# Rotation and early MLP units in the attention's end gap, output steps between score tiles, and no loops

## What was changed

1. `GAP` = 2: behind the attention's last turns, ahead of `x_low` of pair 3, VectorE rotates heads 0 and 1 of the next batch; the MLP keeps six heads, from unit 1 to unit 13. ScalarE's two roundings move ahead of `x_high`. SP issues their loads as soon as pair 2's values have been read; the next batch's two V loads move behind the moves of heads 6 and 7.
2. `EARLY` = 4: TensorE does two of the four chunks of units 0 to 3 ahead of the last values, their third chunk behind them, and the last one once x of pair 3 is there.
3. Output steps 13, 14 and 15 stand between score tiles 1, 2, 3 and 4 of the next batch.
4. VectorE's turns of tiles 0 and 1 move into `first_maxima`, each behind the normalisation of its group; ScalarE copies y after four exps instead of two. Waits that stood at the MLP's end move to the turns that overwrite that memory, or go.
5. The loops over the batches are written out on all five engines.

```diff
--- before.py
+++ after.py
@@ -36,7 +36,8 @@
     AHEAD = FULL + 2
     NB = S // 32
     BEHIND = 4
-    EARLY = 2
+    GAP = 2
+    EARLY = 4
     CHUNKS = [(0, 4), (4, 8), (8, 12), (12, 15), (15, NB)]
 
     ctx = ExitStack()
@@ -283,6 +284,11 @@
                         move_k(b, j - 3)
                     if not starting and j == 6:
                         store_y(b - 1, 0)
+                    if not starting and j == H - 1:
+                        load_v(b, 0)
+                    if not starting and j == H:
+                        values_read(b - 1, 3)
+                        load_v(b, 1)
                     if starting and j == 5:
                         sp.dma_start(taps[:, :, :], conv_w).then_inc(consts_in, 16)
                     if starting and j == 6:
@@ -306,13 +312,10 @@
                     store_y(b, 1)
                     return
                 values_read(b, 2)
-                load_v(b + 1, 0)
-                values_read(b, 3)
-                load_v(b + 1, 1)
                 prepare(b + 1)
                 store_y(b, 1)
 
-            with sp.Fori(0, B - 1) as b:
+            for b in range(B - 1):
                 batch(b, False)
             batch(B - 1, True)
             sp.wait_ge(y_stored, 16 * 2 * B)
@@ -410,10 +413,13 @@
                                 times_v(b, pair, chunk)
 
             def last_values(b):
+                for n in range(EARLY):
+                    early_hidden(b, n)
                 for chunk in range(len(CHUNKS)):
                     times_v(b, PAIRS - 1, chunk)
+                pe.wait_ge(x_split, b * PAIRS + (PAIRS - 1))
                 for n in range(EARLY):
-                    early_hidden(b, n)
+                    hidden_tile(b, n, range(KD - 2, KD - 1))
 
             def gated_mlp(b, last):
                 pe.wait_ge(x_split, b * PAIRS + PAIRS)
@@ -422,12 +428,12 @@
                         hidden_tile(b, n, range(KD) if n >= EARLY else range(KD - 1, KD))
                     if n >= LAG:
                         output_step(b, n - LAG)
-                    if not last and UNITS <= n < UNITS + 2:
-
-                        pe.wait_ge(gated, b * UNITS + (UNITS - 2 if n == UNITS else UNITS))
+                    if not last and n >= UNITS:
+                        if n < UNITS + 2:
+                            pe.wait_ge(gated, b * UNITS + (UNITS - 2 if n == UNITS else UNITS))
                         score(b + 1, *FIRST_TILES[n - UNITS])
                 if not last:
-                    for tile in FIRST_TILES[2:]:
+                    for tile in FIRST_TILES[LAG:]:
                         score(b + 1, *tile)
                     pe.wait_ge(y_copied, 2 * b + 2)
 
@@ -435,16 +441,16 @@
 
                 pe.wait_ge(exps, b * N_SCORES + N_SCORES - (n < 2))
                 if n == 0:
-                    pe.wait_ge(x_split, b * PAIRS + (PAIRS - 1))
+                    pe.wait_ge(x_split, b * PAIRS + (PAIRS - 2))
                     pe.wait_ge(padded, 2)
                     pe.wait_ge(w_split, H)
-                hidden_tile(b, n, range(KD - 1))
+                hidden_tile(b, n, range(KD - 2))
 
             pe.wait_ge(kl_zeroed, 2)
             for tile in FIRST_TILES:
                 score(0, *tile)
             attention(0)
-            with pe.Fori(0, B - 1) as b:
+            for b in range(B - 1):
                 last_values(b)
                 gated_mlp(b, False)
                 attention(b + 1)
@@ -534,17 +540,15 @@
                         load_table(ACT.Exp)
                     if n >= 2:
                         u_high(b, n - 2)
-                    if not last and n % 2 == 1 and 3 <= n <= 2 * H + 1:
-                        rope_high(b + 1, n // 2 - 1)
+                    if not last and n % 2 == 1 and 3 <= n <= 2 * (H - GAP) + 1:
+                        rope_high(b + 1, GAP + n // 2 - 1)
                 if not last:
-                    for tile in FIRST_TILES[:2]:
+                    for tile in FIRST_TILES[:4]:
                         exp_tile(b + 1, *tile)
                 copy_y(b, 1)
                 if not last:
-                    for tile in FIRST_TILES[2:-1]:
+                    for tile in FIRST_TILES[4:-1]:
                         exp_tile(b + 1, *tile)
-                    act.wait_ge(y_stored, (2 * b + 2) * 16)
-                    act.wait_ge(rope_lo, (b + 1) * H + H)
 
             def weights_high(h):
                 raw, hi, _, loaded = weight_chunk(h)
@@ -559,7 +563,9 @@
             act.wait_ge(consts_in, N_CONSTS)
             act.wait_ge(rope_lo, H)
             attention(0, True)
-            with act.Fori(0, B - 1) as b:
+            for b in range(B - 1):
+                for j in range(GAP):
+                    rope_high(b + 1, j)
                 x_high(b, PAIRS - 1)
                 gated_mlp(b, False)
                 attention(b + 1, False)
@@ -629,6 +635,10 @@
                 dve.wait_ge(*tile_normed(b, pair, i))
                 if pair > 0 and i == FULL + 1:
                     dve.wait_ge(pv_done, b * PAIRS + pair)
+                if b > 0 and t == FULL + 1:
+                    dve.wait_ge(y_step, b * UNITS)
+                if b > 0 and t == TILES:
+                    dve.wait_ge(y_stored, 2 * b * 16)
                 nc.vector.transpose(turned[:, turned_slot(pair, i), :], p_tile(pair, i)).then_inc(turned_done, 1)
 
             def x_low(b, pair):
@@ -652,8 +662,6 @@
                                         ALU.mult).then_inc(gated, 1)
 
             def attention(b):
-                turn(b, 0)
-                turn(b, 1)
                 for t in range(AHEAD, N_SCORES + BEHIND):
                     if t < N_SCORES:
                         max_tile(b, *tile_at(t))
@@ -681,19 +689,17 @@
                         apply_gate(b, n - 1)
                     if n < UNITS:
                         tap(b, n, 2, tap1, tap2)
-                    if not last and n % 2 == 0 and 2 <= n <= 2 * H:
-                        rope_add(b + 1, n // 2 - 1)
-                    if not last and n % 2 == 1 and 3 <= n <= 2 * H + 1:
-                        rope_low(b + 1, n // 2 - 1)
-                    if not last and n % 2 == 1 and n // 2 < H:
-                        times_cos(b + 1, n // 2)
-                        times_sin(b + 1, n // 2)
+                    if not last and n % 2 == 0 and 2 <= n <= 2 * (H - GAP):
+                        rope_add(b + 1, GAP + n // 2 - 1)
+                    if not last and n % 2 == 1 and 3 <= n <= 2 * (H - GAP) + 1:
+                        rope_low(b + 1, GAP + n // 2 - 1)
+                    if not last and n % 2 == 1 and n // 2 < H - GAP:
+                        times_cos(b + 1, GAP + n // 2)
+                        times_sin(b + 1, GAP + n // 2)
                     if not last and n == TAIL_STEP:
                         set_tails(b + 1, 0)
                 if not last:
                     first_maxima(b + 1)
-                    dve.wait_ge(y_step, b * UNITS + UNITS)
-                    dve.wait_ge(y_stored, (2 * b + 2) * 16)
 
             TAIL_STEP = 12
 
@@ -705,10 +711,12 @@
                 reciprocals(b, 0, 0)
                 max_tile(b, 0, 3)
                 normalise_group(b, 0)
+                turn(b, 0)
                 max_tile(b, 0, 4)
                 add_eps(b, 0, 1)
                 reciprocals(b, 0, 1)
                 normalise_group(b, 1)
+                turn(b, 1)
                 max_tile(b, 0, 5)
                 add_eps(b, 0, 2)
                 reciprocals(b, 0, 2)
@@ -736,7 +744,13 @@
             first_maxima(0)
             dve.wait_ge(consts_in, N_CONSTS)
             attention(0)
-            with dve.Fori(0, B - 1) as b:
+            for b in range(B - 1):
+                for j in range(GAP):
+                    times_cos(b + 1, j)
+                    times_sin(b + 1, j)
+                    rope_add(b + 1, j)
+                for j in range(GAP):
+                    rope_low(b + 1, j)
                 x_low(b, PAIRS - 1)
                 gated_mlp(b, False)
                 attention(b + 1)
@@ -798,8 +812,6 @@
                 for n in range(UNITS + 2):
                     if n >= 2:
                         u_low(b, n - 2)
-                if not last:
-                    pool.wait_ge(y_step, b * UNITS + UNITS)
 
             nc.gpsimd.memset(QT[:, :, :].bitcast(F32), 0.0).then_inc(zeroed, 1)
             pool.wait_ge(tables_in, N_TABLES)
@@ -807,7 +819,7 @@
                 times_sin(0, j)
 
             attention(0, True)
-            with pool.Fori(0, B - 1) as b:
+            for b in range(B - 1):
                 gated_mlp(b, False)
                 attention(b + 1, False)
             gated_mlp(B - 1, True)
```

## The computation

```python
q_rot, k_rot = rotate(q), rotate(k)        # x1*cos - x2*sin, x1*sin + x2*cos
scores = scale * q_rot @ k_rot.T
attn = exp(scores - max(scores)); attn = attn / (sum(attn) + 1e-09)
x = (attn @ v) as (batch, position, 8 * 64)
h = relu(x @ w_in)                          # 512 -> 1024
conv = sum over k of conv_w[k] * h[position + k - 1]
y = (h * sigmoid(conv)) @ w_out             # 1024 -> 512
```

## Baseline

| | us |
|---|---|
| median of 3 runs | 574.83 |
| lowest, highest | 572.93, 576.76 |
| profiled execution, its own time | 577.52 |
| its span | 575.7 |
| TensorE busy | 456.1 |
| VectorE busy | 419.3 |
| ScalarE busy | 280.5 |
| GpSimd busy | 202.7 |

### One profiled run, no edit

How to read it: one execution, slowest core, us unless ns; L and a number is a source line. 1 busy time by engine, 2 the same in 40 slices (tenths; PEclk the granted TensorE clock), 3 DMA queues, 4 the chain that set the end, 5 groups by cost and what they waited for, 6 DMA issues and landing times.

```text
span 575.7 us, 17377 instructions
## 1 busy us (share of the span) xinstructions
PE 456.1 (79%) x6784; PEld 407.9 (71%) x6784; DVE 419.3 (73%) x796; ACT 280.5 (49%) x655; POOL 202.7 (35%) x277
## 2 busy tenths in 40 slices
PE   0045777859998699869998699869998698869996
PEld 0034656758998577659998477658998476659996
DVE  6978487727997987837997987836997979845441
ACT  1232555515766453525766453425666445425542
POOL 5312577522331254422331254421431244421221
PEclk9999979779999597979999597889999789889999
DMA  6888322025567011225567011224567102200011
GB/s 205 232 246 248 143 84 84 3 85 202 150 194 183 15 47 42 84 88 193 158 177 189 27 37 51 83 89 170 167 175 181 52 2 85 84 4 1 2 42 42
DMA packets 24368, 62.56 MB, mean 109 GB/s; under 512 B 3296, under 2 KB 7392, under 8 KB 21984
## 3 DMA queue, kind: packets, MB, share of 16 engines
q1 hardware_dynamic: 24288, 61.43, 34.3%
HBM read 42.55 MB, written 4.72 MB: 82 GB/s over the span
## 4 chain that ended last, share of the span: by engine, by line
PE 51%; DVE 18%; issue 12%; DMA 7%; POOL 4%; ACT 4%; SPq 2%; DVEq 0%; POOLq 0%; ACTq 0%
PE banks L366 15%; PE banks L338 6%; DVE neg_max L607 5%; PE banks L398 4%; PE banks L400 4%; PE banks L399 4%; PE banks L382 4%; PE banks L384 4%; PE banks L383 4%; DVE turned L632 3%; PE banks L339 3%; DVE conv L643 3%; DMA Q<-K 2%; DMA xs<-qk_swapped_dram 2%; DVE xs L592 2%
## 5 line engine op out<-in xcount | busy, mean ns | idle before, releaser
L472 ACT ACTIVATE P<-banks,neg_max 128x576 f32<-128x576 f32 x144 | 106.8, 742 | 134.3 <-DVE neg_max L607 133.2
L338 PE MATMUL banks<-K,Q 128*128 128x288 f32 x256 | 98.0, 393 | 76.1 <-ACT P L472 42.1
L607 DVE TENSOR_REDUCE neg_max<-banks 128x1 f32<-128x576 f32 x144 | 106.5, 742 | 42.0 <-PE banks L339 33.6
L338 PEld LDWEIGHTS banks<-K,Q 128*128 128x128 f32 x256 | 58.3, 228 | 104.6 <-ACT P L472 56.8
L761 POOL TENSOR_SCALAR P<-P,recip 128x576 f32<-128x576 f32 x124 | 91.9, 752 | 103.3 <-DVE recip L624 103.3
L366 PE MATMUL banks<-turned,V 32*64 32x128 f32 (+1 forms) x4608 | 109.9, 322 | 21.6 <-DVE turned L632 20.4
L765 POOL TENSOR_TENSOR u_lo<-u,u_hi 128x288 fp32r<-128x288 f32 x64 | 61.9, 968 | 173.8 <-ACT u_hi L505 173.8
L366 PEld LDWEIGHTS banks<-turned,V 32*64 32x64 f32 x4608 | 90.3, 146 | 33.9 <-issue 29.2
L632 DVE STREAM_TRANSPOSE turned<-P 128x576 f32<-128x576 f32 x144 | 109.0, 761 | 3.2 <-PE banks L366 3.1
L643 DVE SCALAR_TENSOR_TENSOR conv<-banks,taps,conv 128x288 f32<-128x288 f32 x128 | 65.8, 514 | 37.7 <-ACT conv L494 37.4
L339 PE MATMUL banks<-KL,Q 128*128 128x288 f32 x256 | 84.3, 340 | 0.0
(11 more groups left out here) (50 smaller groups left out, 620.2 us busy)
## 6 DMA issues: line engine op xcount, KB each, us to landing
V<-v_rows_dram SPq DMA_DIRECT2D x16, 1152.0 KB, 5.1
xc<-qk_dram SPq DMA_DIRECT2D x28, 288.0 KB, 2.9
xs<-qk_swapped_dram SPq DMA_DIRECT2D x28, 288.0 KB, 4.2
KL<-Q SPq DMA_DIRECT2D x32, 144.0 KB, 3.8
Q<-K SPq DMA_DIRECT2D x32, 144.0 KB, 3.6
K<-K SPq DMA_DIRECT2D x32, 144.0 KB, 3.0
y_dram<-y_sb SPq DMA_DIRECT2D x8, 576.0 KB, 3.3
wi_raw<-w_in_dram SPq DMA_DIRECT2D x1, 2048.0 KB, 8.0
```

What stands on the lines that cost most here:

```text
L338: nc.tensor.matmul(out, Q[:, h, qc], K[:, h, cols], start=True, stop=False)
L472: nc.scalar.activation(dst, src, ACT.Exp, bias=neg_max[:, c:c + 1], scale=1.0, accum_out=row_sum[:, c:c + 1]).then_inc(exps, 1)
L607: nc.vector.tensor_reduce(out=neg_max[:, c:c + 1], in_=banks[:, 2 * (t % 2):2 * (t % 2) + 2, 0:HALF], axis=AX.XY, op=ALU.max, negate=True) ...
```

## Timing with the edit

Faster: a run takes 1.6% less time than it did.

The changed kernel took 567.61 us (median of four runs, 565.97 to 570.48), the kernel before 575.8 beside it on the same chip (572.93 to 580.98). The ratio is 0.984, with a 95% interval from 0.980 to 0.989: faster by 1.6%, where 2.1% had been forecast (562.6). 567.6 lies outside the forecast's own range (559 to 566) and inside the wider one that takes in the rivals (557 to 568.5). The profiled executions give the same difference: a span of 566.9 us against 575.7, 8.8 us less where the sum said 12.2.

What follows compares the result with a forecast made beforehand. No engine full: VectorE and TensorE trade tiles in attention, a gap follows, and TensorE bounds the MLP from unit 5. Terms -7.0 - 0.6 + 3.6 - 8.2 = -12.2 us; 574.8 - 12.2 = 562.6 us, range 559 to 566.

Steps and rivals of the forecast that it cites:

- the two rivals at 568.4 and 567.1: Last values stay slow, 568.4; attention's start at half clock gives back part of the MLP-end gain, 567.1; chance 0.1 each.
- its own signs of being wrong: Values' blocks staying above 7 us, x waiting for the rotation, or attention longer from maximum 6 to the last turn.
- Early units, -7.0 for the values' blocks: Early MLP matmuls fill TensorE's halt before pair 3's values, so each block runs at 2.4 GHz in 5.8 us: -7.0 us.
- the last values stay slow, or the queue is the limit: Last values' blocks: the 1.4 us halt or the queue limits them, only 1.2 of 7.0 us come, 568.4; chance 0.1.
- The first units, -0.6: MLP's start: first ReLU about 0.15 us sooner after the values, -0.6 us in four batches; TensorE's other saving becomes halts.
- The clock there, +3.6: MLP's start: TensorE's clock falls to 1.2 GHz about when unit 4 starts, 0.9 us lost four times, +3.6 us.
- the clock holds: Rival at the MLP's start: the clock does not fall, the 3.6 us are not paid, 559.0 us; chance 0.2.
- Rotation in the gap, 0: Attention's end: VectorE rotates two heads in 5.6 us before pair 3's x is ready, normally at no cost.
- The MLP's end, -8.2: MLP's end: maximum of score tile 6 starts 2.7 us sooner, three times, -8.2 us.
- No loops, 0: Loops over batches: bodies were fetched again every pass anyway, so straight code costs no more; nothing taken.
- slower by instruction supply: Rival: straight code brings halts for instructions in each of 80 value chunks; half exposed, about 578 us; chance 0.04.
- The attention, 0: Attention: its first 13.7 us at half clock stay; shifting clock falls give +-1 us a batch, either way.

Runs made afterwards that it cites:

- early_undone: Changed kernel with EARLY = 2 and the early units behind the last values again, three chunks each: 568.33 us, ratio 0.984 to the kernel before.
- straight_before: Kernel before the change with only its hardware loops written out: 578.61 us, ratio 1.004 to the kernel before.
- loops_back: Changed kernel with the hardware loops back on all five engines: 572.86 us, ratio 0.993 to the kernel before.
- rotation_undone: Changed kernel with GAP = 0, all eight heads rotated in the MLP again: 571.83 us, ratio 0.993 to the kernel before.
- order_undone: Changed kernel with output steps 13 to 15 ahead of score tiles 2 to 5 again and y copied after two exps: 570.73 us, ratio 0.991.
- late_loads: Changed kernel with the loads of head 2 and all behind it waiting for the end of the last values: 565.05 us, ratio 0.979 to the kernel before.
- padded_code: Changed kernel with 112 more semaphore increments in batch 2's attention and 128 in batch 4's, where TensorE waits: 566.39 us, ratio 0.983.
- turns_undone: Changed kernel with only VectorE's turns of tiles 0 and 1 back at the attention's start: 572.34 us, ratio 0.991 to the kernel before.
- values_twice: Changed kernel with each block of the last pair's values computed twice, to the same result: 607.36 us, ratio 1.055 to the kernel before.
- shifted_code: Changed kernel with 64 more semaphore increments at the start of TensorE's program: 565.77 us, ratio 0.980 to the kernel before.
- only_order: Kernel before with loops written out, the new output and score order and the earlier turns; GAP = 0, old early units: 575.17 us, ratio 0.999.

## Review

### Why the prediction was right, and where it was not

**The sum** said -12.2, the spans say -8.8, the medians -8.2. The direction held, and so did "faster by over 1%"; the forecast's own range of 559 to 566 did not. The measured 567.6 lies next to the two rivals at 568.4 and 567.1, each of which had a chance of 0.1. That the sum came as near as 3.3 us is partly luck: the values' term promised 4.8 us too much and the MLP's end 1.5; against this, the clock's price at the MLP's start was 2.7 too high, and a gain of 0.6 was missing.

By its own signs of being wrong, the blocks failed in two of four batches: 7.94 and 7.08 us stayed above 7. The pair's x did not wait for the rotation, and m6 to the last turn grew by 0.2 us of 178.

**Early units, -7.0 for the values' blocks: wrong.** The clock part of the step was right: 1.00 through all four blocks, 5.4 to 5.9 us of work each. The step that failed is "I take the whole block at 2.4 GHz, 5.8 us", with "This includes the halts of 0.39 us and the like ... which a loop's jump ahead of them may cause". The changed kernel has no jump, and the halts are there. They are TensorE's supply of instructions, 3.7 us for 128 matmuls that take 2.43 at full clock, and they grew from about 1.25 to 5.4 us. The term measured -2.2. By early_undone, whose blocks are 29.3 us, only 1.3 of this belongs to the early units. The rival *the last values stay slow, or the queue is the limit* had the right half in its second clause; I gave it 0.1 because only a row about the clock was weighed against it. The row that should have spoken was in hand: the 0.39 us halt ahead of 72 matmuls, in a block at 0.73 of the clock. It too ended 1.35 us behind the end of a packet of instructions, and a halt for instructions must grow where the matmuls between run faster. Whether the jump had a part in it stays open: straight_before has no halt over 0.2 us in its blocks, but their clock was lower as well (0.63 to 0.72).

**Values behind the last turn: missed, -0.6.** TensorE reacts 0.05 us behind the last turn instead of 0.22 to 0.27. The sum had no term for it.

**The first units, -0.6: right in kind.** Where the clock holds, V's end to O is 0.33, 0.18 and 0.23 us shorter (batches 1, 3, 4). TensorE's halts ahead of unit 4 (2.70 us) and unit 5 (0.69) stand where they were put, at 3.0 and 0.9. "The won TensorE time becomes a halt" is the whole story of the early units.

**The clock there, +3.6: mechanism seen, count too high for this execution.** Here the clock fell in one batch of four and cost 1.0 us against the kernel before (12.19 against 11.17), 1.2 against a batch without a fall, near the 0.9 that was charged four times. In the nine profiled executions with the early units ahead of the values, of which this one has the fewest falls, the clock fell between V's end and O in 24 batches of 36: three each in loops_back, rotation_undone, order_undone, late_loads and padded_code, two in turns_undone and values_twice, all four in shifted_code. A fall cost 0.3 to 1.2 us. In the five executions with the old early units, where the halt ahead of unit 4 is 0.3 us, it fell in one batch of 20 (straight_before's second). So the fall does belong to the early units' longer halt, and it costs about 2 us in a typical execution, up to 3.6 in shifted_code; in which batches it comes was not predictable from these traces. The working also has a small slip: 6.95 + 3.2 is 0.80 us past 9.35, where it says 0.65. The rule cited from the Trainium skill ("TensorE: Matmul & The Clock Gate", section "A second HAM failure mode: psum-queue depth-cycling") agrees with this in direction. The first rival, *the clock holds*, came about in three batches of four here, and in one of three over all the runs.

**Rotation in the gap, 0: right.** It is over at 253.0, and `x_low` waits until 256.03. What the sum had nothing for: TensorE waits 0.46 and 0.78 us for a y copy in batches 1 and 3. In the kernel before there was no such wait; what brings it is open.

**The MLP's end, -8.2: right to the tenth where nothing interferes.** The working had output step 15 end at 313.1 and m6 at 318.3 on the old trace's time, 43.7 us behind O and 5.2 us after; batch 2 has 43.84 and 5.17, and gains 2.64 of the forecast 2.7. Batches 1 and 3 lose the y copy's wait and gain 2.0: -6.7 in all. The turn moved ahead was counted at 0.67; turns_undone has 0.70. What the working did not say is that this term rests on the rotation: "Without two heads' work VectorE is through early" was worth 0.33 us in it. Without the rotation in the gap nearly the whole term goes: only_order wins 9.6 us behind step 15 and gives 8.9 back ahead of it, and is 7.1 us longer from O to m6 than early_undone (154.5 and 147.4).

**No loops, 0: right by itself** (1.004 for straight_before), but not beside the early units: there TensorE stands still for 3.53 and 3.89 us at the two jumps back, and the span is 3.4 us longer. The rival *slower by instruction supply* had the right cause and the wrong place. Halts come with the number of instructions run without a pause, not with each of the 80 chunks: of the changed kernel's 5.4 us of such halts in the values, none lies in a chunk between score tiles.

**The attention, 0: right.** m6 to the last turn is 178.0 against 177.8; the gain stays.

### What to carry to other kernels

Before costing a stretch of many small instructions at a higher clock, compute its rate of instructions: 256 of them in 2.43 us outran the supply here, and a halt called "issue" inside a block at a reduced clock is a sign that the clock's gain may partly turn into halts. A change that shortens one engine's wait for another is worth its sum only if the other engine is free to take part: test such pairs together and apart, since two parts here gave 0.7% and 0.5% alone and 2.0% together. One profile is not enough to count an event that comes and goes between executions, such as the fall of the clock here. And filling a halt is worth something only if what waits behind the filled work does not then wait for the same third engine; look at whether an existing halt hid something, as here the loop's jump.

### What the runs showed of the hardware

- TensorE's instructions come in packets of 16.4 KB, 256 instructions (0.87 MB in 53 packets). In one long stretch of small matmuls, with their weight loads, the supply settles at 3.73 us for 256; beside heavy transfers single halts of 2.5 to 3.5 us were seen. The places of the halts move with the code, instruction for instruction.
- Behind a wait 225 matmuls (450 instructions) ran at full clock without a halt (padded_code). In the values' blocks a halt ended 1.2 to 1.6 us behind the end of a packet.
- The jump back of a hardware loop cost TensorE 3.89 us before the next matmul in batch 3 of loops_back (3.53 in batch 2). Writing the loops out did not raise the traffic of instructions: 64 bytes each, either way.
- The clock fell in the middle of a busy stretch, right behind a broken one: 0.54 over 255.20 to 258.90, in which TensorE worked without a pause, behind the block with halts of 0.49 and 1.57 us.
- The start of the kernel varies between executions: over the fourteen profiled ones TensorE's first matmul came between 30.84 and 36.37 us, with the same instructions ahead of it, but for 64 semaphore increments in shifted_code. A profiled span should be compared from there.
